# Gate logits computed as rows, a later mask copy in the attention, and a second output slice with its own buffer

## The edit

- The gate logits are computed with the gate weights as the stationary operand (16 rows of result, 384 tokens as columns): four groups of 8 matmuls in place of twelve tiles of 8. ScalarE copies each group to SBUF, and twelve transposes with a 16x16 identity bring the tokens back to the partitions; one reduction on VectorE then replaces two.
- Three of the groups stand behind the last slices of the MLP, in place of three quarters of the first expert unit, which move behind the MLP's end; the fourth follows the first of these quarters. The unit's quarters use the banks turned by one.
- The Sinkhorn rounds begin two quarters earlier, and each stands ahead of a quarter's low half instead of behind it.
- The second slice of the first expert's output weights has SBUF buffers of its own, and GpSimd splits it one MLP slice earlier.
- In the attention ScalarE copies the mask rows behind the probabilities' high halves instead of ahead of them. One late conversion (`x_hi`) moves from slice 8 to slice 10 of the second chunk.

```diff
@@ tensor engine
-            def gate_tile(tt):
-                b, ts = tt // QT, slice((tt % QT) * P, (tt % QT + 1) * P)
-                if tt == 0:
+            def gate_rows(c):
+                if c == 0:
                     pe.wait_ge(wg_ready, 2)
-                pe.wait_ge(x2_lo, (tt // CT + 1) * DT)
+                if c < NCH - 1:
+                    pe.wait_ge(hid_read, (NCH - 1) * FT + 12 + c + 1)
+                    pe.wait_ge(x2_lo, (c + 1) * DT)
+                else:
+                    pe.wait_ge(x2_lo, c * DT + 2)
                 for k in range(DT):
+                    if c == NCH - 1 and k >= 2:
+                        pe.wait_ge(x2_lo, c * DT + k + 1)
                     for m, xt_ in enumerate((XTh, XTl)):
-                        last = pe.matmul(gate_logit(tt), xt_[:, b, k, ts], wgs[:, k, :], start=False,
-                                         stop=(k == DT - 1 and m == 1), skip_group_check=True)
+                        last = pe.matmul(ps[0:2 * E, GATE_BANK[c], 0:HS], wgs[:, k, :], x_chunk(xt_, c, k),
+                                         start=(k == 0 and m == 0), stop=(k == DT - 1 and m == 1))
+                last.then_inc(gate_rowed, 1)
+
+            def gate_transposes():
+                for tt in range(NT):
+                    c, i = tt // CT, tt % CT
+                    if i == 0:
+                        pe.wait_ge(gate_copied, c + 1)
+                    last = pe.transpose(ps[:, 4, tt * 2 * E:(tt + 1) * 2 * E], gate_row(c)[:, i * P:(i + 1) * P],
+                                        id16[0:2 * E, :])
                 last.then_inc(gate_logits, 1)
@@ mlp_chunk
+                    elif f + AHEAD - FT < NCH - 1:
+                        gate_rows(f + AHEAD - FT)
                     else:
-                        plain_quarter(0, f + AHEAD - FT)
+                        plain_quarter(0, 0)
                     mlp_out(c, f)
-                    if not more and 3 <= f < 3 + NT - CT:
-                        gate_tile(f - 3)
@@ first_expert, tensor engine
+                plain_quarter(0, 1)
+                gate_rows(NCH - 1)
+                plain_quarter(0, 2)
+                gate_transposes()
+                plain_quarter(0, 3)
                 for kind, s in expert_plan(0):
...
-                        if s == 1 and q == 1:
-                            for tt in range(NT - CT, NT):
-                                gate_tile(tt)
@@ plain_quarter
-                if s == 0:
-                    pe.wait_ge(hid_read, (NCH - 1) * FT + 12 + q + 1)
-                at_least(pe, h_lo, 4 * (s - 1) + q + 1)
-                o = ps[:, q, 0:HS]
+                if s == 0 and q == 0:
+                    pe.wait_ge(hid_read, NCH * FT)
+                elif s == 0:
+                    pe.wait_ge(gate_copied, q)
+                elif s == 1:
+                    pe.wait_ge(h_lo, min(q + 2, 4))
+                else:
+                    pe.wait_ge(h_lo, 4 * (s - 1) + q + 1)
+                o = ps[:, plain_bank(s, q), 0:HS]
@@ attention step, scalar engine
-                if nxt and s in (5, 7):
-                    mask_to_rows(pair + 1, (s - 5) // 2)
                 if s == 1 and current and not (isinstance(pair, int) and pair < 2):
                     x_hi(pair - 2)
...
                     queries_hi(pair + 1)
+                if nxt and s in (5, 7):
+                    mask_to_rows(pair + 1, (s - 5) // 2)
@@ first_expert, scalar engine
-                plain_hidden(0)
+                for c in range(NCH - 1):
+                    gate_copy(c)
+                plain_hidden(0, (0,))
                 x2_hi_part(NCH - 1)
+                plain_hidden(0, (1,))
+                gate_copy(NCH - 1)
+                plain_hidden(0, (2, 3))
+                gate_exp()
@@ first_expert, vector engine
-                for q in range(4):
-                    hidden_lo(0, 0, q)
+                hidden_lo(0, 0, 0)
                 x2_lo_part(NCH - 1)
                 gate_pads()
+                hidden_lo(0, 0, 1)
+                hidden_lo(0, 0, 2)
+                gate_start()
+                hidden_lo(0, 0, 3)
+                gate_exponent()
...
                         for q in range(4):
-                            if s == 1 and q == 2:
-                                gate_start()
-                            hidden_lo(0, s, q)
-                            if (s, q) >= (1, 2) and r < SINK:
+                            if r < SINK:
                                 sinkhorn_round(r)
                                 r += 1
+                            hidden_lo(0, s, q)
@@ gpsimd
+                hi, lo = w2_of(e, j)
-                pool.tensor_scalar(w2h[b][:], raw2[:], 1.0, 0.0, ALU.mult, ALU.add).then_inc(w2_hi, 1)
+                pool.tensor_scalar(hi[:], raw2[:], 1.0, 0.0, ALU.mult, ALU.add).then_inc(w2_hi, 1)
...
-            pool.wait_ge(mlp_done, NCH * FT)
+            pool.wait_ge(mlp_done, NCH * FT - 1)
             w2_part(0, 1)
```

More of the change, by code:

```diff
@@ L82, in pack @@
             return got, start
-        (XTh, XTl, ab, babs, wgf, wgs), o_win = pack(
+        (XTh, XTl, ab, babs, wgf, wgs, id16), o_win = pack(
             0, ("XTh", [P, B, DT, S], F32R), ("XTl", [P, B, DT, S], F32R),
             ("ab", [P, 4], F32), ("babs", [P, 3], F32), ("wgf", [P, DT, E], F32),
-            ("wgs", [P, DT, 2 * E], F32R))
+            ("wgs", [P, DT, 2 * E], F32R), ("id16", [P, 2 * E], F32))
         (winh, winl), o_free = pack(o_win, ("winh", [P, FT, DT, P], F32R), ("winl", [P, FT, DT, P], F32R))
@@ L162, in build @@
         (hh3, hl3), _ = pack(o_free, ("hh3", [P, 2, 2, HS], F32R), ("hl3", [P, 2, 2, HS], F32R))
+        (w2h_e,), _ = pack(o_win + 23552, ("w2h_e", [P, 2, DM], F32R))
+        (w2l_e,), _ = pack(o_win + 32768, ("w2l_e", [P, 2, DM], F32R))
+        (gate_ra,), _ = pack(o_win + 4096, ("gate_ra", [P, 2, HS], F32))
+        (gate_rb,), _ = pack(o_win + 50176, ("gate_rb", [P, 2, HS], F32))
         w1h, w1l, w2h, w2l = (w1h0, w1h1), (w1l0, w1l1), (w2h0, w2h1), (w2l0, w2l1)
@@ L221, in build @@
         gate_ready = sem("gate_ready")
+        gate_rowed, gate_copied = sem("gate_rowed"), sem("gate_copied")
         gate_logits = sem("gate_logits")
@@ L240, in build @@
         stored = sem("stored")
-        NCONST = 3
+        NCONST = 4
         ROWS = 16 * 8
@@ L318, in hbuf_free, with gate_row, plain_bank, w2_of @@
             return ((e * NU + s) - 1) * YU
-        def gate_logit(tt):
-            return ps[:, 4 + tt // QT, HS + (tt % QT) * 2 * E:HS + (tt % QT + 1) * 2 * E]
+        GATE_BANK = (0, 1, 2, 5)
+        def gate_row(c):
+            return (gate_ra, gate_rb)[c // 2][0:2 * E, c % 2, :]
+        def plain_bank(s, q):
+            return (q + 3) % 4 if s == 0 else q
+        def w2_of(e, j):
+            if isinstance(e, int) and e == 0 and j == 1:
+                return w2h_e, w2l_e
+            return w2h[j % 2], w2l[j % 2]
         def w1_free(e, j):
@@ L425, in _ @@
             sp.dma_start(bwork[:, 0:2], b_d).then_inc(const_in, 16)
+            sp.dma_start(id16[0:2 * E, :], ident_d[0:2 * E, 0:2 * E]).then_inc(const_in, 16)
             sp.dma_start(wgf[:], w_gate.rearrange("(k p) e -> p k e", p=P)).then_inc(const_in, 16)
@@ L785, in expert_out @@
                 u = e * NU + s
-                b, hb = j % 2, hbuf(e, s)
+                hb = hbuf(e, s)
+                w2hi, w2lo = w2_of(e, j)
                 pe.wait_ge(h_lo, 4 * (u + 1))
@@ L791, in expert_out @@
                     if isinstance(e, int) and e == 0 and s == 0 and i == 0:
-                        pe.wait_ge(sk_step, 2)
+                        pe.wait_ge(sk_step, 1)
                     o = ps[:, 4 + (s * YU + i) % 4, :]
@@ L796, in expert_out @@
                         lh, ll = (x[hb][:, fh, thalf, t * P:(t + 1) * P] for x in (hh, hl))
-                        pe.matmul(o, lh, w2h[b][:, fh, :], start=(fh == 0), stop=False)
-                        pe.matmul(o, lh, w2l[b][:, fh, :], start=False, stop=False)
-                        last = pe.matmul(o, ll, w2h[b][:, fh, :], start=False, stop=(fh == 1))
+                        pe.matmul(o, lh, w2hi[:, fh, :], start=(fh == 0), stop=False)
+                        pe.matmul(o, lh, w2lo[:, fh, :], start=False, stop=False)
+                        last = pe.matmul(o, ll, w2hi[:, fh, :], start=False, stop=(fh == 1))
                     last.then_inc(y_done, 1)
             def first_expert():
+                plain_quarter(0, 1)
[3 more added lines that the diff above has]
+                plain_quarter(0, 3)
                 for kind, s in expert_plan(0):
@@ L979, in mlp_step @@
                     wout_piece_hi(f)
-                if isinstance(c, int) and c == 1 and f == 8:
+                if isinstance(c, int) and c == 1 and f == 10:
                     x_hi(NP - 1)
@@ L1018, in hidden_hi, with plain_hidden, gate_copy @@
                 act.activation(hh[hbuf(e, s)][:, fh, thalf, :], ps[:, bank, 0:HS], ACT.Relu).then_inc(h_hi, 1)
```

(37 more changed lines are left out.)

## The program it belongs to

```python
# attention: B=2, H=8, S=768, D=64; scores masked where the clusters of query and key differ
scores = np.where(mask, scale * q @ k.T, -1e9);  x = softmax(scores) @ v
# MLP: x[1536, 512], w_in[512, 2048], w_out[2048, 512]
h = x @ w_in
g = (a0 + a1*h + a2*h**2 + a3*h**3) / (1 + |b0|*|h| + |b1|*h**2 + 1e-6)
x = g @ w_out
# experts: w_gate[512, 8], w1[8, 512, 1024], w2[8, 1024, 512]
logits = x @ w_gate;  P = np.exp(logits - logits.max())
for _ in range(8):
    P /= P.sum(1, keepdims=True) + 1e-9
    P /= P.sum(0, keepdims=True) + 1e-9
    P *= N / E
out = sum(P[:, e:e+1] * (np.maximum(x @ w1[e], 0) @ w2[e]) for e in range(8))
```

## The kernel as it stood

| what | value |
| --- | --- |
| time, median of 3 runs | 1541.73 us (1541.46 to 1542.6) |
| profiled execution, its own time | 1541.09 us |
| span of the profile | 1539.2 us |
| TensorE busy | 1524.3 us (99%) |
| VectorE busy | 1041.4 us (68%) |
| ScalarE busy | 581.6 us (38%) |
| GpSimd busy | 556.0 us (36%) |
| granted TensorE clock | 0.998 |
| chain that ended last | PE 94%, issue 2%, DVE 2%, ACT 2% |

### One profiled run, no edit

One profiled execution on the slowest core, in us unless ns is written; L12 is line 12 of the kernel. 1 busy time (PEld: TensorE's weight loads), 2 busy tenths in 40 slices (PEclk: granted clock), 3 DMA queues, 4 the chain that ended last, 5 costly groups with the idle time before them and its releaser, 6 DMA issues.

```text
span 1539.2 us, 25017 instructions
## 1 busy us (share of the span) xinstructions
PE 1524.3 (99%) x8305; PEld 1414.7 (92%) x8305; DVE 1041.4 (68%) x1828; ACT 581.6 (38%) x1219; POOL 556.0 (36%) x402
## 2 busy tenths in 40 slices
PE   9999999999999999999999999999999999999998
PEld 8999999999999988999898989889989898989997
DVE  7888888998988664356565556556565656565655
ACT  7889888877876510211111111111111111111111
POOL 3456652001002115974343262343432434434310
PEclk9999999999999999999999999999999999999999
DMA  5767765000001001011010110110101101011002
GB/s 153 185 173 183 194 162 163 4 0 1 1 1 52 18 14 41 15 56 42 28 42 14 42 55 14 41 33 24 53 14 42 41 27 42 17 38 55 14 14 82
DMA packets 74722, 84.28 MB, mean 55 GB/s; under 512 B 6768, under 2 KB 53008, under 8 KB 74640
## 3 DMA queue, kind: packets, MB, share of 16 engines
q1 hardware_dynamic: 74640, 83.33, 19.6%
HBM read 54.65 MB, written 3.19 MB: 38 GB/s over the span
## 4 chain that ended last, share of the span: by engine, by line
PE 94%; issue 2%; DVE 2%; ACT 2%; POOL 0%; ACTq 0%; DVEq 0%; POOLq 0%
PE ps L798 11%; PE ps L797 11%; PE ps L799 11%; PE ps L688 9%; PE ps L687 9%; PE ps L686 9%; PE ps L614 4%; PE ps L598 3%; PE ps L723 3%; PE ps L641 3%; PE ps L724 3%; PE ps L725 3%; PE ps L643 3%; PE ps L642 3%; PE ps L580 2%
## 5 line engine op out<-in xcount | busy, mean ns | idle before, releaser
L1363 DVE SCALAR_TENSOR_TENSOR acc<-ps,gate,acc 128x512 f32<-128x512 f32 x372 | 279.0, 750 | 186.5 <-PE ps L799 186.5
L797 PE MATMUL ps<-w2h,hh 128*128 128x512 f32 x768 | 299.1, 389 | 1.5 <-DVE acc L1360 1.5
L798 PE MATMUL ps<-w2l,hh 128*128 128x512 f32 x768 | 299.0, 389 | 0.0
L799 PE MATMUL ps<-w2h,hl 128*128 128x512 f32 x768 | 299.0, 389 | 0.0
L1018 ACT ACTIVATE hh<-ps 128x384 fp32r<-128x384 f32 x256 | 119.5, 490 | 371.4 <-PE ps L688 210.5
L1326 DVE SCALAR_TENSOR_TENSOR hl<-ps,hh 128x384 fp32r<-128x384 f32 x256 | 141.5, 553 | 96.4 <-ACT hh L1018 90.4
L1056 ACT ACTIVATE p1s<-ps 128x384 f32<-128x384 f32 x56 | 27.5, 492 | 452.9 <-PE ps L688 452.9
L799 PEld LDWEIGHTS ps<-w2h,hl 128*128 128x128 f32 x768 | 144.2, 188 | 30.1
L797 PEld LDWEIGHTS ps<-w2h,hh 128*128 128x128 f32 x768 | 144.2, 188 | 30.0 <-DVE acc L1360 1.9
L798 PEld LDWEIGHTS ps<-w2l,hh 128*128 128x128 f32 x768 | 144.2, 188 | 28.0
L1558 POOL TENSOR_SCALAR w1h<-raw 128x1792 fp32r<-128x1792 f32 x28 | 47.8, 1707 | 286.3 <-PE ps L688 285.9
(11 more groups left out here) (173 smaller groups left out, 3396.6 us busy)
## 6 DMA issues: line engine op xcount, KB each, us to landing
raw<-in_w SPq DMA_DIRECT2D x64, 256.0 KB, 3.2
raw<-in_w SPq DMA_DIRECT2D x32, 512.0 KB, 3.6
K<-KH SPq DMA_DIRECT2D x30, 192.0 KB, 3.0
Q<-QH SPq DMA_DIRECT2D x30, 192.0 KB, 3.3
win_raw<-in_w_in SPq DMA_DIRECT2D x16, 256.0 KB, 4.0
Kraw<-in_kT SPq DMA_DIRECT2D x8, 384.0 KB, 3.6
Qraw<-in_qT SPq DMA_DIRECT2D x8, 384.0 KB, 4.4
vraw<-in_v SPq DMA_DIRECT2D x8, 384.0 KB, 4.3
```

What stands on the lines that cost most here:

```text
L797: pe.matmul(o, lh, w2h[b][:, fh, :], start=(fh == 0), stop=False)
L798: pe.matmul(o, lh, w2l[b][:, fh, :], start=False, stop=False)
L799: last = pe.matmul(o, ll, w2h[b][:, fh, :], start=False, stop=(fh == 1))
L1363: dve.scalar_tensor_tensor(out=acc[:, tt, :], in0=y, scalar=g, in1=acc[:, tt, :], op0=ALU.mult, op1=ALU.add).then_inc(y_added, 1)
```

## A guess before measuring

TensorE, busy for 99% of the span, was taken to bound the kernel wherever the change acts. Gate 4.0 us, attention 3.0 us and Sinkhorn rounds net zero: 1541.7 - 4.0 - 3.0 = 1534.7 us, range 1531.5 to 1538.5 us.

## Timing with the edit

The edit saved 0.83% of the run time.

The changed kernel takes 1529.3 us (median of 6 runs, 1528.85 to 1531.58) against 1542.5 us of the kernel before in the same session: a ratio of 0.9917, with a 95% interval of 0.9904 to 0.993, or 11 to 15 us less.

What follows compares the result with a forecast made beforehand.

Steps and rivals of the forecast that it cites:

- The gate matmuls: Gate on TensorE: twelve tiles, 10.8 us, replaced by 32 matmuls, 5.6 us, and twelve transposes, 1.2 us; gain about 4.0 us.
- The attention: Attention: TensorE waits 4.9 us in 13 waits for low halves; mask copies placed behind the high halves give 3 us back.
- The late conversion: Second MLP chunk: the single x_hi shift on ScalarE lies off the path; no gain counted.
- The Sinkhorn rounds: Layer's end: VectorE falls 5 us behind over eight rounds; 0 to 2 us new waits replace 1.5 us; net zero.
- The strongest way to the other side: Late mask rows cost seven pairs over 1 us each, last gate rows hold TensorE: about 1545 us; chance of slower 0.03.

Runs made afterwards that it cites:

- the gate part alone: Changed kernel with x_hi back in slice 8, mask rows ahead of high halves, Sinkhorn rounds behind low halves: 1534.8 us against 1540.8 of the kernel before (0.996).

## Afterwards

### Why the prediction was right in its direction and too small in its size

The prediction said 1534.7 us, in a range from 1531.5 to 1538.5; measured were 1529.3 us, 13.2 us below the kernel before (interval 11 to 15). The cause is not one thing: of the 11.5 us that the stages show, 5.3 are the mask order in the attention, 4.9 the gate with what follows it, 1.2 the late conversion, and the rest, 0.1 to 0.2, a side effect of addresses. Against the 7.0 us of the prediction, three terms were too small: the attention by 2.3 us, the late conversion, put at nothing, by 1.2, and the gate with what follows it, 4.9 us in place of 4.0, by 0.9. With the addresses that is the whole 4.5 us by which the stages missed; 1.7 us more, by which the medians differ, stay open.

- **The gate matmuls (predicted 4.0 us): right.** Ninety-six matmuls of 16 columns, 10.8 us with what they cost their neighbours, gave way to 32 of 384 columns and twelve small transposes, at the rates that the prediction took from the trace. Read from the starts, the new work costs 5.6 us and about 1.0 us, so 4.2 us were saved. With the gate part alone the stage was 4.4 us shorter, in which a new stop and a lost one are netted. A matmul of a gate tile cost 0.11 us although it streams only 16 columns. The Trainium skill, "TensorE: Matmul & The Clock Gate", section "LDWEIGHTS (loading the stationary operand)", says that a weight load costs by its columns; by its formula that is an estimate of 107 ns for the 128 here. The trace agrees with its 0.11 us. Behind 384 moving columns the load does not set the pace: matmuls with 16 and with 128 columns to load follow each other at 0.17 us alike.
- **The attention (predicted 3.0 us): the right mechanism, wrongly sized.** The step that failed was to take TensorE's idle time, 4.9 us in 13 waits, as all there was to win, and a part of it as the gain. The idle time did fall by the 3 us that was forecast (3.1, to 1.8 us in 6 waits), but the stage fell by 5.3 us. The mask order alone, in the kernel before, shortened it by 4.8 us; put back alone into the changed kernel it gave back 6.3 us, 1.3 of them in one wait that no other kernel has. The waits of the weight loads fell by 5.2 us. A matmul's recorded end is late (0.34 us long at a distance of 0.17), so a delay under about 0.17 us leaves no idle time at all, and a longer one is shown too short. The Trainium skill, "TensorE: Matmul & The Clock Gate", section "Step-by-step: what each phase is for", says that the drain of one matmul overlaps the filling of the next and that only a matmul alone pays for it. That fits a stop that costs more than the idle time it shows, though no run here measures the drain itself.
- **The late conversion (predicted: off the path): wrong.** It was put at nothing without a reason. In the kernel before, ScalarE waited 3.4 us for GpSimd's sum ahead of this conversion, and TensorE stood for 1.3 us behind it; the wait is among TensorE's waits of that trace and was passed over. With the conversion put back alone the MLP took 1.2 us more.
- **The Sinkhorn rounds (predicted: net zero): right in parts, for a reason not seen.** The prediction set 0 to 2 us of new waits, from VectorE's falling behind, against the 1.5 us of the first output unit. VectorE did fall behind as forecast, and the weight loads then waited 1.0 us for low halves (0.3 us of idle time of the matmuls). The first output unit's wait did not go because of the rounds' new place: it stays away with the rounds put back alone. In the kernel before, the logits were complete only inside the second unit, and VectorE waited 3.3 us for GpSimd in the exponent before the first round; now the exponent is over when the rounds begin. With the rounds in their old place the first expert was 1.3 us shorter; moving them ahead of the low halves then cost 0.7 us. Net it was a gain of 0.6 us.
- **What no reading of the diff gave.** The transposes' identity takes 64 bytes of each partition and moves all that lies behind it. With such a gap alone the time did not change (1540.9 against 1541.0 us), but the MLP became 1.2 us shorter and the experts 0.9 us longer.
- **The strongest way to the other side** was that the mask rows would come too late for the next head's scores. There is no wait of a scores matmul for these rows in the changed kernel, and none at the MLP's end for the last group of gate rows or its copy.

What stays open: the stages sum to 11.5 us and the medians differ by 13.2 us, with 11.5 inside the interval; the rest is not explained. Part of it may be the start, which differs by execution, but that is not shown. The kernel before took 1540.8 us in the next session, where the changed kernel was not run again. The second output slice's own buffer was not tried by itself.

### What to carry to other kernels

On an engine that is 99% busy, small orders on its helpers still count: whatever a helper engine does between two stages of a chain that feeds TensorE, put it behind the chain's product if its own reader can wait, and look through all of the engine's waits for those that a moved line touches, also when the move looks like a trifle. Size such a gain by the waits of the weight loads, or by the distance of starts, not by the idle time of the matmuls alone (weight loads against stage: 5.2 and 5.3 us for the mask order, 1.2 and 1.2 for the conversion, 1.0 and 1.0 for the rounds). Put the long operand of a small product into the moving place, and compare kernels that differ by 1 us stage by stage, since a start alone can move a median by 2 to 3 us.

### What the runs showed of the hardware

The first matmuls of the attention's preparation run at one of two speeds, or partly at each, by execution. In the kernel before:

```profile
6.00 1.50 PE L555 MATMUL ps<-cB,Kraw 128*128 128x32 f32 x12 [0.64 <-ACT cB L837]
7.33 1.62 PE L555 MATMUL ps<-cB,Qraw 128*128 128x32 f32 x12
```

and in the changed kernel:

```profile
6.07 2.74 PE L573 MATMUL ps<-cB,Kraw 128*128 128x32 f32 x12 [0.64 <-ACT cB L877]
8.62 2.75 PE L573 MATMUL ps<-cB,Qraw 128*128 128x32 f32 x12
```

Twelve of them take 1.33 us in one and 2.55 us in the other. Kernels that share this code to the letter were found at either speed, so it is no effect of the change; the start was 18.3 to 21.3 us long. The profile prints a granted clock of 1.00 for all of this stretch in the changed kernel, but that is no reading: its trace holds no clock record before 13.8 us, and time without a record counts as full. The starts tell the level. In the kernel before the records begin at 5.2 us with 1.00, the level of 2.4 GHz; from 8.6 to 12.0 us the granted clock reads 0.50, the level of 1.2 GHz, and the matmuls of 384 columns that run there start 0.320 us apart. In the changed kernel the same matmuls start 0.320 us apart too, and 0.176 us from 13.8 us on, just where its first record, of 1.00, begins. With the mask order alone, whose start was the longest, the first record begins at 16.5 us. In each of these the matmuls had run nearly back to back since 1.3 us. So the long start is TensorE at its lower level for longer, and a mean clock of 1.00 over a whole execution is here a sign of a long start and not of a short one. Why the level rises earlier in one execution than in another is open.

The second surprise is the 64 bytes: a shift of the addresses changes the pace of back-to-back matmuls by 0.3 to 0.5% (0.1742 to 0.1733 us for 384 columns, 0.2270 to 0.2278 us for 512), in one direction for one operand set and in the other for the next. All six kernels with the 64 bytes have the new distances within 0.0001 us, and both without them the old ones. Which operand does it was not tried.
